# Key loads ahead of value loads: SyncE's load order in a fused delta-rule attention and MLP kernel

## The chip, the cores and the metric

The kernel runs as one program on one core of one Trainium2 chip. The metric is the device time of one execution in microseconds (us), and the number quoted is the median of the timed executions. Beside them stands one execution recorded by the hardware profiler, from which all rows below are taken.

Names of engines in this document: PE is TensorE, DVE is VectorE, ACT is ScalarE, POOL is GpSimd, SP is SyncE. SP computes nothing here; it issues the DMA transfers and waits for semaphores, strictly in the order of its program.

## What is computed

Inputs are q, k and v of shape 4 x 8 x 768 x 48 (batch, heads, sequence, head size), a gate beta, and the weights of two MLP layers. The first part is a delta-rule recurrence over the sequence; layer one mixes the sequence through a low-rank product, layer two through a two-dimensional Fourier transform.

```
k_n = k / (norm(k) + 1e-6)
for t in range(S):
    y[:, :, t] = q_t @ state
    v_old      = state applied to k_n_t
    state      = state + beta_t * outer(k_n_t, v_t - v_old)
x = y, heads side by side (4 x 768 x 384)
u = x + (x^T @ U @ V)^T ;  x = u + relu(u @ w1) @ w2          (layer 1)
u = x + real(fft2(x)) ;    x = u + relu(norm(u) @ w1) @ w2    (layer 2)
```

## The kernel before

**Attention.** The sequence is cut into six chunks of 128 steps. Within a chunk the recurrence is solved in closed form: a triangular 128 x 128 system per head is inverted by block merging in six levels (names z and x in the code), and the old state enters by products. The four batch entries are handled two at a time, so there are NPAIR = 12 pairs, numbered 0 to 11; pair c is chunk c // 2 and batch entries 2 (c % 2) and the next. Within a pair, g = 0, 1 is the batch entry.

The loop is software-pipelined by hand. Each engine has a list called body(s), run for s from -2 to 10, in which it does steps of up to four pairs: the end of pair s - 1, the middle of pair s, the start of pair s + 1 and the key preparation of pair s + 2. The order inside each list is written out and fixed; engines meet only through semaphores. On each engine an instruction that waits holds up all that stand behind it.

**Keys.** The keys of pair c are loaded into k_raw, of which there is one buffer. POOL squares them (squares, L610), DVE sums the squares (square_sums, L955), ACT takes the root (L1213), DVE adds the small constant and takes the reciprocal (L962, L964), and POOL multiplies k_raw by it (normalise, L621), which gives kn. Then k_raw is free again. This happens in body(c - 2). In the same body POOL computes kb, the keys times beta, of the pair before (gated_keys, L646), between the squares and the normalisation; it waits there for PE's state product (update, L1538).

**Other steps named below.** DVE: merge (L855) and first (L928) select elements of two tiles under a mask; first reads first_mask and n_h, both in SBUF; new_state (L896) adds to the state; gram (L913) scales and masks a product from PSUM. POOL: low (L657) subtracts the high part of the right side from v_in; it is done twice for each pair and g. PE: output (L1508, L1512), which for pairs 0 and 1 has no product with the state; old_values (L1469), turn_n (L1585), keys (L1555). For pairs 6 and 7 PE and ACT do a small extra step (middle).

**Loads.** SP's three helpers wait as follows.

- load_keys(pair): until normalise of pair - 1 is done (semaphore s_kn).
- load_queries(pair): until output of pair - 3 is done; there are three buffers (NQ = 3).
- load_values(pair): until low of pair - 2, second time, is done (semaphore s_rlo), for each g; there are two buffers.

Each helper issues two DMAs, one for each g. Values of pair c are first read late in body(c) from pair 2 on, keys of pair c in body(c - 2), queries of pair c at the end of body(c - 2). The loop that the change touches is:

```
            for pair in range(2, NPAIR):
                load_keys(pair)
                load_queries(pair)
                load_values(pair)
```

**After the attention.** The two MLP layers run as a long sequence of steps in which PE multiplies in three parts (L1315 to L1317), with weights staged by SP, ACT and DVE. SP's loads of these stand behind the loop above.

Of the kernel before, what the change touches and what calls it, by code (L numbers as in the profile page):

```python
# [22 lines left out]
NPAIR = NC * B // 2  # L23
# [70 lines left out]
def mirror_u(sp, mem):  # L94
    u, u_mem, half = mem["U"], mem["u_mem"], S // 2
    sp.dma_start(u_mem[0:1], u[half:half + 1]).then_inc(mem["s_spill"], 16)
    sp.dma_start(by_columns(u_mem[1:half], 2), by_columns(u[S - 1:half:-1], 2)).then_inc(mem["s_spill"], 16)
# [99 lines left out]
def network(nc, ctx, x_sb, q_t, q_mid, k, v, beta, cst, mem, weights, side):  # L197
# [185 lines left out]
    def hop_count(c, n):  # L383

        return 6 * c - min(c, 2) - max(0, c - NPAIR + 2) + n - (c < 2)
# [117 lines left out]
    with nc.Block() as block:  # L503

        @block.sync
        def _(sp):
            def load_keys(pair):
                if pair > 0:
                    sp.wait_ge(s_kn, pair)
                for g in range(2):  # L510
                    sp.dma_start(k_raw[:, g],
                                 k[2 * (pair % 2) + g, :, C * (pair // 2):C * (pair // 2) + C, :].rearrange("h p d -> p h d")
                                 ).then_inc(s_k, 16)

            def load_queries(pair):
                for g in range(2):
                    if pair >= NQ:
                        sp.wait_ge(s_c[g], hop_count(pair - NQ, 5))
                    sp.dma_start(kq_t[pair % NQ][:, g, :, 1], q_t[2 * (pair % 2) + g, pair // 2]).then_inc(s_q[pair % NQ], 16)

            def load_values(pair):
                for g in range(2):
                    if pair >= 2:
                        sp.wait_ge(s_rlo[g], 2 * pair - 2)
                    sp.dma_start(v_in[pair % 2][:, g],
                                 v[2 * (pair % 2) + g, :, C * (pair // 2):C * (pair // 2) + C, :].rearrange("h p d -> p h d")
                                 ).then_inc(s_v[pair % 2], 16)
# [11 lines left out]
            load_values(1)  # L539
            sp.dma_start(q_row[:].rearrange("p b a -> p (b a)"), q_mid).then_inc(s_q_row, 16)  # L540
            mirror_u(sp, mem)
            for pair in range(2, NPAIR):
                load_keys(pair)
                load_queries(pair)
                load_values(pair)

            def load(what):

# [1215 lines left out]
```

## Time and profile before

| | us |
|---|---|
| timed runs, median of 3 | 1069.9 |
| timed runs, lowest and highest | 1069.82 and 1073.09 |
| the profiled execution | 1074.34 |
| span of the profiled execution, first to last instruction | 1072.5 |
| PE busy | 1016.9 |
| DVE busy | 545.9 |
| ACT busy | 397.3 |
| POOL busy | 167.9 |

The profiled execution is one more execution of the same program; its span leaves out what lies before the first and behind the last instruction. Attention takes about the first third of the span, the MLP layers the rest. Busy time of PE counts matrix products; loads of its weights run beside them. The mean granted clock of PE over the span is 0.995 of full speed, full speed being 2.4 GHz.

### The profile page before, as it was taken

Reading aid. Unit: us, or ns where it says so; the run is one execution under the profiler, and the core shown is the slowest. Engines: PE = TensorE matmul, PEld = TensorE weight load, DVE = VectorE, ACT = ScalarE, POOL = GpSimd, SP = SyncE. Lnnn points to the kernel's source line nnn. Section 1 sums busy time; section 2 is a strip of 40 time slices with the busy share of each in tenths; the row PEclk is TensorE's granted clock in tenths of the full one; section 3 lists DMA queues with packets and bytes.
Section 4 is the critical chain, followed back from the end, with each engine's and each line's share of the span. In section 5 each row is a group of like instructions: output and inputs, shape, how many; then the busy total and the mean of one; then the engine's idle time right before and its main releaser. Section 6 shows DMA issues by size and latency. Waiting matters only on the chain.

```text
span 1072.5 us, 25901 instructions
## 1 busy us (share of the span) xinstructions
PE 1016.9 (95%) x11250; PEld 958.0 (89%) x11250; DVE 545.9 (51%) x1075; ACT 397.3 (37%) x762; POOL 167.9 (16%) x216
## 2 busy tenths in 40 slices
PE   4888898889999999999999999999999999999998
PEld 3667777778888799999999999999999999999998
DVE  6778777877887742422222343464244333434222
ACT  4766676667777541311111112242112112211211
POOL 7334444444443200000000000000000000000000
PEclk9999999999999999999999999999999999999999
DMA  6122222211221130200000000120100010010001
GB/s 136 32 51 52 52 52 46 48 26 45 52 53 43 52 114 30 74 1 1 1 1 1 2 1 1 56 92 2 35 11 23 9 38 23 1 37 9 23 23 44
DMA packets 80879, 37.26 MB, mean 35 GB/s; under 512 B 53320, under 2 KB 79744, under 8 KB 80768
## 3 DMA queue, kind: packets, MB, share of 16 engines
q1 hardware_dynamic: 80768, 35.61, 12.5%
q8 instruction: 90, 1.47, 0.6%
q14 instruction: 21, 0.17, 0.1%
HBM read 30.89 MB, written 7.13 MB: 35 GB/s over the span
## 4 chain that ended last, share of the span: by engine, by line
PE 80%; issue 7%; ACT 5%; DVE 5%; POOL 2%; DMA 0%; DVEq 0%; SPq 0%; POOLq 0%; ACTq 0%
PE zb L1315 9%; PE zb L1317 9%; PE zb L1316 9%; PE xb L1315 6%; PE xb L1316 6%; PE xb L1317 6%; PE pb L1315 4%; PE pb L1317 4%; PE pb L1316 4%; PE xb L1452 3%; PE pb L1572 3%; PE cb L1496 2%; ACT xi L1146 2%; PE zb L1432 2%; PE cb L1315 1%
## 5 line engine op out<-in xcount | busy, mean ns | idle before, releaser
L760 DVE SCALAR_TENSOR_TENSOR hid_l<-zb,hid_h 128x384 fp32r<-128x384 f32 x192 | 107.0, 557 | 364.8 <-ACT hid_h L1106 364.7
L1106 ACT ACTIVATE hid_h<-zb 128x384 fp32r<-128x384 f32 x192 | 94.4, 492 | 497.0 <-PE zb L1317 497.0
L1315 PE MATMUL zb<-act_h,w1h 128*128 128x384 f32 x576 | 193.2, 335 | 0.0
L1317 PE MATMUL zb<-act_h,w1l 128*128 128x384 f32 x576 | 192.7, 335 | 0.0
L1316 PE MATMUL zb<-act_l,w1h 128*128 128x384 f32 x576 | 192.4, 334 | 0.0
L1315 PE MATMUL xb<-w2h,hid_h 128*128 128x384 f32 x384 | 133.6, 348 | 0.5
L1316 PE MATMUL xb<-w2l,hid_h 128*128 128x384 f32 x384 | 128.7, 335 | 0.0
L1317 PE MATMUL xb<-w2h,hid_l 128*128 128x384 f32 x384 | 128.6, 335 | 0.0
L855 DVE CAST_PREDICATED zi<-merge_mask,zb 128x512 f16<-128x512 uint8 x144 | 99.6, 700 | 33.8 <-PE zb L1432 33.0
L1146 ACT CAST xi<-xb 128x512 f16<-128x512 f32 x144 | 85.6, 595 | 63.7 <-PE xb L1452 61.5
L1315 PEld LDWEIGHTS zb<-act_h,w1h 128*128 128x128 f32 x576 | 108.1, 188 | 0.5
L1316 PEld LDWEIGHTS zb<-act_l,w1h 128*128 128x128 f32 x576 | 108.1, 188 | 0.0
L1317 PEld LDWEIGHTS zb<-act_h,w1l 128*128 128x128 f32 x576 | 108.1, 188 | 0.0
L913 DVE SCALAR_TENSOR_TENSOR nr<-pb,beta_now,gram_mask 128x256 f32<-128x256 f32 x180 | 74.7, 478 | 29.3 <-PE pb L1572 28.0
L733 POOL CAST a_h<-low_rank 97x127 fp32r<-97x127 f32 (+1 forms) x8 | 2.3, 290 | 536.3 <-DVE low_rank L803 536.3
L1315 PEld LDWEIGHTS xb<-w2h,hid_h 128*128 128x128 f32 x384 | 72.2, 188 | 2.7 <-issue 1.6
L1146 ACT CAST xi_t<-xb 128x512 f16<-128x512 f32 x120 | 71.5, 596 | 6.7 <-PE xb L1452 6.7
L1316 PEld LDWEIGHTS xb<-w2l,hid_h 128*128 128x128 f32 x384 | 72.3, 188 | 0.4
L1317 PEld LDWEIGHTS xb<-w2h,hid_l 128*128 128x128 f32 x384 | 72.1, 188 | 0.0
L1317 PE MATMUL pb<-w2h,hid_l 128*128 128x384 f32 x192 | 64.2, 334 | 0.0
L1315 PE MATMUL pb<-w2h,hid_h 128*128 128x384 f32 x192 | 64.2, 334 | 0.0
L1316 PE MATMUL pb<-w2l,hid_h 128*128 128x384 f32 x192 | 64.1, 334 | 0.0
(202 smaller groups left out, 1774.5 us busy)
## 6 DMA issues: line engine op xcount, KB each, us to landing
stage<-moe_w_ch SPq DMA_DIRECT2D x24, 384.0 KB, 3.3
kq_t<-q_t SPq DMA_DIRECT2D x24, 256.0 KB, 3.6
k_raw<-k SPq DMA_DIRECT2D x24, 192.0 KB, 3.5
v_in<-v SPq DMA_DIRECT2D x24, 192.0 KB, 2.8
y_mem<-x_sb SPq DMA_DIRECT2D x12, 192.0 KB, 7.0
out<-x_sb SPq DMA_DIRECT2D x12, 192.0 KB
out<-y_mem SPq DMA_DIRECT2D x8, 192.0 KB
stage<-c_dft_s SPq DMA_DIRECT2D x3, 385.0 KB, 3.0
```

The source lines that it names most:

```text
L760: nc.vector.scalar_tensor_tensor(hid_l[:, f % 2], up_b[f % 2][:, 0:HALF], 0.0, hid_h[:, f % 2], ALU.max, ALU.subtract).then_inc(m_hl, 1)
L855: nc.vector.copy_predicated(blocks_all(zi[:, lv - 1, g], 1 << lv, 1), merge_mask[:, lv - 1].rearrange("p (n b) -> p n b", b=1 << lv), zb[g ...
L913: last = nc.vector.scalar_tensor_tensor(nr[c % NQ][:, g, h], gram_bank(c, g, j, n)[:, 256 * u:256 * u + 256], beta_now[:, c % 2, g, h:h + ...
L1106: nc.scalar.activation(hid_h[:, f % 2], up_b[f % 2][:, 0:HALF], ACT.Relu).then_inc(m_hh, 1)
L1146: nc.scalar.copy(blocks_all(dst, 1 << lv, 1 - n), xb[n][:].rearrange("p (n b) -> p n b", b=1 << lv)).then_inc(s_xev[n], 1)
L1315: nc.tensor.matmul(bank, ah, bh, start=start, stop=False)
L1316: nc.tensor.matmul(bank, ah, bl, start=False, stop=False)
L1317: return nc.tensor.matmul(bank, al, bh, start=False, stop=stop)
L1432: last = nc.tensor.matmul(zb[g][:, 64 * u:64 * u + 64], n_t[:, 2 * (c % 2) + g, u], blocks(x[:, u], 1 << lv, 1), start=True, stop=True)
L1452: last = nc.tensor.matmul(xb[n][:, 64 * u:64 * u + 64], a, b, start=True, stop=True)
L1496: last = nc.tensor.matmul(cb[g][lo:lo + DP, DP * h:DP * h + D], nr[c % NQ][:, g, h, lo:lo + DP], x0[:, g, h], start=True, stop=True)
L1572: last = nc.tensor.matmul(gram_bank(c, g, j, n)[:, 256 * u:256 * u + 256], pair[:, 0], pair.rearrange("p a t -> p (a t)"), start=True, sto ...
```

## The change

Only SP's order of issue changes. Keys and queries of pair 2 are loaded as before; from there on the keys of each pair are issued ahead of the values of the pair before it, and its queries behind them. The helpers and their waits are the same, and so is the number of transfers.

```
-            for pair in range(2, NPAIR):
+            load_keys(2)
+            load_queries(2)
+            for pair in range(3, NPAIR):
                 load_keys(pair)
+                load_values(pair - 1)
                 load_queries(pair)
-                load_values(pair)
+            load_values(NPAIR - 1)
```

So the order was k2 q2 v2 k3 q3 v3 k4 ..., and is now k2 q2 k3 v2 q3 k4 v3 q4 ... k11 v10 q11 v11.

## Rows read from the trace of the kernel before

**Rows 1.** the page's busy times: us (share of span) xinstructions, engine by engine.

```profile
PE 1016.9 (95%) x11250; PEld 958.0 (89%) x11250; DVE 545.9 (51%) x1075; ACT 397.3 (37%) x762; POOL 167.9 (16%) x216
```

**Rows 2.** each engine's busy time by stretch, with granted clock (columns in header).

```profile
125.22:154.66 29.44, 26.04 (x620) 22.62 (x618) 23.42 (x46) 19.89 (x37) 12.68 (x14) 1.00 0.21 47
273.67:300.86 27.19, 25.73 (x620) 22.57 (x618) 22.15 (x46) 19.79 (x37) 12.32 (x15) 1.00 0.23 52
600.00:800.00 200.00, 199.89 (x1156) 196.33 (x1155) 87.70 (x182) 46.88 (x95) 3.00 (x16) 1.00 0.08 26
```

**Rows 3.** waits in bodies 1 to 9: total us, times, longest.

```profile
DVE norms L955 <- POOL k_sq L610: 11.1, 9, 1.9
...
POOL k_sq L610 <- DMA k_raw<-k: 48.6, 9, 5.9
```

**Rows 4.** chain that ended last, body 4: start, us, what.

```profile
148.61 0.92 POOL r_lo L657
149.53 5.88 issue
...
155.45 1.48 POOL k_sq L610
```

**Rows 5.** timeline of POOL and SP: start, us, instruction, count [idle <-releaser].

```profile
131.49 1.72 POOL L621 TENSOR_TENSOR kn<-k_raw,norms 128x768 f32<-128x768 f32 x1 [0.17 <-POOL kb L646]
...
144.65 5.28 SPq L525 DMA_DIRECT2D v_in<-v  x2
149.97 2.43 SPq L511 DMA_DIRECT2D k_raw<-k  x2
```

**Rows 6.** timeline, all engines, body 4.

```profile
156.95 0.95 DVE L955 TENSOR_REDUCE norms<-k_sq 128x16 f32<-128x768 f32 x1 [1.61 <-POOL k_sq L610]
...
157.82 0.73 DVE L928 COPY_PREDICATED x<-first_mask,n_h 128x512 f16<-128x512 uint8 x1
...
159.29 1.47 POOL L646 TENSOR_TENSOR kb<-kn,beta_now 128x768 f32<-128x768 f32 x1 [2.37 <-PE cb L1538]
...
159.40 1.94 DVE L928 COPY_PREDICATED x<-first_mask,n_h 128x512 f16<-128x512 uint8 x1
...
162.00 0.88 PE L1469 MATMUL cb<-state,kq_t 128*64 128x96 f32 x16 [1.61 <-DVE state L896]
```

**Rows 7.** timelines of POOL, DVE and ACT, body 7.

```profile
244.44 1.47 POOL L610 TENSOR_TENSOR k_sq<-k_raw 128x768 f32<-128x768 f32 x1 [5.09 <-DMA k_raw<-k]
248.86 1.52 POOL L646 TENSOR_TENSOR kb<-kn,beta_now 128x768 f32<-128x768 f32 x1 [2.95 <-PE cb L1538]
...
252.84 0.92 POOL L657 TENSOR_TENSOR r_lo<-v_in,r_hi 128x384 bf16<-128x384 f32 x1 [0.67 <-ACT r_hi L1161]
...
244.49 0.68 DVE L855 CAST_PREDICATED zi<-merge_mask,zb 128x512 f16<-128x512 uint8 x1
245.94 0.95 DVE L955 TENSOR_REDUCE norms<-k_sq 128x16 f32<-128x768 f32 x1 [0.77 <-POOL k_sq L610]
...
248.02 0.17 DVE L962 TENSOR_SCALAR norms<-norms 128x16 f32<-128x16 f32 x1
...
248.40 0.68 DVE L928 COPY_PREDICATED x<-first_mask,n_h 128x512 f16<-128x512 uint8 x1
...
247.50 0.23 ACT L1213 ACTIVATE norms<-norms 128x16 f32<-128x16 f32 x1
```

**Rows 8.** line L928 alone, bodies 1 to 6: stretch, busy us (count), clock.

```profile
60.00:238.40 178.40, 16.06 (x12) 0.99 0.21 47
```

**Rows 9.** PE's timeline and busy time by stretch, body 1.

```profile
75.39 0.41 PE L1452 MATMUL xb<-zi,xi_t 128*128 128x64 f16 x8 [2.12 <-DVE zi L855]
...
77.00:79.00 2.00, 2.00 (x24) 1.94 (x21) 1.42 (x3) 0.84 (x2) 0.00 (x0) 0.53 0.00 0
79.00:81.00 2.00, 2.00 (x31) 1.86 (x30) 0.00 (x0) 2.00 (x5) 1.09 (x2) 0.61 0.05 12
```

**Rows 10.** line L913: duration ns min/median/max, first and last start.

```profile
L913 DVE SCALAR_TENSOR_TENSOR nr<-pb,beta_now,gram_mask x180: 472/476/487, 14.8 to 327.8; 128x256 f32<-128x256 f32 x180
```

## The prediction

> **What bounds the kernel now.** I read the page first. TensorE (PE) is busy for 1016.9 us of a span of 1072.5 us, but unevenly [rows 1]. The table by stretch shows how: between 600 and 800 us PE has work for 199.89 of 200 us, while one body of the attention loop around 140 us has 26.04 us of PE work in 29.44 us, and one around 287 us has 25.73 us in 27.19 us [rows 2]. Bodies here are counted by s; the first of these is body 3, the second body 8. They do the same work at the same granted clock (1.00), so 2.25 us of body 3 are waits which body 8 does not have.
>
> The waits by engine name the suspect. In the nine bodies s = 1 to 9 VectorE (DVE) waits 9 times, 11.1 us together, for the squares of the keys (L610 on GpSimd, POOL), and POOL waits 9 times, 48.6 us together, for the keys' DMA ahead of those squares [rows 3]. The chain of waits confirms that this is on the path: in body 4 it goes from POOL's subtraction at 148.61 us (L657) over 5.88 us of "issue", in which it finds no engine at work, to the squares at 155.45 us [rows 4]. The queue of SyncE (SP) shows what fills the 5.88 us. SP issues pair 5's second value load once L657 is done, since that load waits for it; only then, at 149.97 us, does it issue the keys of pair 6 (k_raw), and these have landed when the squares start at 155.45 us [rows 4, 5]. The keys themselves had been allowed much earlier: they wait for the last reader of k_raw, the normalisation L621 of pair 5, which ran from 131.49 to 133.21 us [rows 5]. It is head-of-line blocking: an early load stands behind a late one.
>
> **What the change moves.** No instruction is added or removed. From pair 3 on, the keys of the next pair stand ahead of the values of this pair, so 18 key loads (9 pairs of 2, 192 KB a pair) are issued right behind L621 of the body before. In body 4's terms: two issues of 1 to 2.4 us together from about 133.3 us [rows 5], landed by about 139 us if I allow the same 5.5 us from first issue to squares as today (155.45 - 149.97), and wanted at 149.53 us, when POOL reaches the squares [rows 4]. The margin is 10 us. What is moved past what, on SP: values(n) now stand behind keys(n+1), whose wait ends at 133.2 us, 11 us before the values' own release at 144.65 us [rows 5], so this costs nothing; if that cover were gone, it would be values, needed a whole body later, that are late. queries(n+1) still stand behind values(n) and lose two key issues ahead of them: never later than today. SP has no other work here and POOL's DMA queue is not used. Check and output keep their places, as far as the diff goes: no engine's order but SP's is touched. The order at both ends is the same set of loads: keys and queries of pair 2 come as before, values of pair 11 last.
>
> **Term 1, the wait itself.** With the squares done at 149.53 + 1.47 = 151.0 us, DVE's reduction L955 never waits. That takes away 11.1 us in nine bodies [rows 3], but not all of it reaches what follows. In body 7 DVE waited 0.77 us at L955; yet L962, two steps on, needs ScalarE's (ACT) root L1213, which ran at 247.50 us after ACT's own work and did not wait for DVE. It ends at 247.73 us, so L962 could start at 247.76 us instead of 248.02 us [rows 7]: 0.26 us gained, 0.51 us lost. I apply the 0.51 us to bodies 3 to 9 (3.6 us in all). In bodies 1 and 2 PE's output product is shorter (pairs 0 and 1 have no old state to multiply), so PE and ACT are ahead of DVE there and I take nothing off. Term 1 is 11.1 - 3.6 = 7.5 us.
>
> **Term 2, a stall that the wait brings about.** In body 4 the selection L928 takes 1.94 us at 159.40 us, and in body 7 the same instruction takes 0.68 us at 248.40 us [rows 6, 7]. The difference is POOL: in body 4 kb (L646) started at 159.29 us, 0.11 us ahead of L928, and L928 ends 0.6 us after kb does; in body 7 kb started at 248.86 us, behind L928. In the stretch of bodies 1 to 6 the 12 runs of L928 take 16.06 us [rows 8]. Six of them run clear of kb (0.73 us as at 157.82 us, 4.4 us in all), so the other six take 1.94 us each: blocked in all six, and 6 x (1.94 - 0.68) = 7.6 us. kb is released by PE's product L1538, not by DVE. If DVE comes 1.1 us earlier in body 4, L928 starts at 158.3 us, kb at about 159.0 us as PE gains only a little, and L928 is through before it. The same follows in the other five, by a margin of 0.5 to 0.7 us.
> The Trainium skill has the rule in "SBUF — State Buffer", section "Who interferes with whom": a DVE instruction with two inputs in SBUF and a GpSimd instruction that reads SBUF exclude each other, and the one that starts first holds the ports to its end. By that, the sum keeps term 2 whole; the 1.94 us above agree with it.
>
> Does the path behind follow? PE idles 1.61 us for DVE's state addition in body 4 (L1469 at 162.00 us), and the path goes on through DVE to PE. DVE's wait at L955 is 1.61 us too (156.95 us) [rows 6]. The gain of such a body is then 1.61 - 0.51 + 1.26 = 2.36 us, and 29.44 - 2.36 = 27.08 us; body 8, whose L928 runs clear and which has a small wait left, measures 27.19 us today [rows 2], so the two ways agree to 0.1 us. What is late next is POOL and PE together: in body 7 POOL waited 0.67 us for ACT at L657, so it has 0.4 us to spare after a gain of 0.26 us [rows 7].
>
> **Term 3, the clock in body 1.** PE's granted clock is 0.53 in 77 to 79 us and 0.61 in 79 to 81 us, so mostly 1.2 GHz, after PE had idled 2.12 us for DVE [rows 9]. PE is busy in all of these 4 us; at full clock the same work would take 2 x 0.53 + 2 x 0.61 = 2.3 us. That bounds the cost at 0 and 1.7 us; as some of the work behind also waits for ACT, I take 1.5 us. Body 1 gains most (its wait was the longest, 1.9 us [rows 3]), which closes the gap to about 0.3 us (2.12 us less what DVE gains over PE), so I count the 1.5 us as gained.
>
> **Sum:** 7.5 + 7.6 + 1.5 = 16.6 us. All of it is in the first 325 us; behind it PE is full and everything shifts. The profiled execution took 1074.34 us (its span and 1.8 us around it), which gives 1057.7 us. The timed runs took 1069.82 to 1073.09 us: 4.4 us less at the median. The later part has no waits that vary, but the blocked selections do: L928 missed kb by only 0.11 us in body 4 [rows 6], so key loads that land a few tenths earlier free some bodies of the 1.26 us (four of them would be 5.0 us). So the 4.4 us may be stalls that those runs did not have (then 1057.7 us is right for them as well), or something common to both (then 1069.9 - 16.6 = 1053.3 us). I take the middle, 1055.5 us.
>
> **Rivals.**
> *The selection stays blocked* (chance 0.13). PE's update and with it kb would come earlier by as much as DVE does, so kb still starts first. For it: in body 4 kb started only 0.11 us ahead, which shows how close they are. Against it: body 7, with a wait of 0.77 us left, was clear. Gain 7.5 + 1.5 = 9 us: 1060.9 us.
> *POOL's own chain takes over* (0.12): L1538, kb, kn, L657. kn takes up to 1.72 us [rows 5], and I gave POOL 0.4 us to spare. If it lacks 0.3 us in each of nine bodies the time is 2.7 us higher: 1058.2 us.
> *Nothing to gain* (0.05): the keys' wait is replaced by another of equal length, for instance at queries that now come too late. Against it is their issue order, which only lost work ahead. 1069.9 us.
> *The earlier squares block DVE* (0.04). They move from DVE's idle time to 149.5 to 151.0 us, where DVE feeds PE. Were its gram products L913 (two operands in SBUF beside PSUM) or merges L855 held for 1.47 us, DVE would reach L955 1.47 us late in every body. Bodies 7 to 9 wait some 2.1 us today (0.7 us each, as in body 7), bodies 1 to 6 the other 9.0 us. In bodies 1 to 6 the hold, 8.8 us, about equals that and L928 stays blocked; in bodies 7 to 9 it costs 4.4 us against 2.1 us, and L928 becomes blocked in bodies 7 and 8 (2.5 us): 4.7 us slower, 1074.6 us. In all 9 x hold + 2.5 - 11.1 us, which turns positive at a hold of 0.96 us. Against it: L855 ran 0.68 us at 244.49 us beside squares that started at 244.44 us [rows 7], and the 180 runs of L913 all took 472 to 487 ns [rows 10], although there are 16 or so of them in every body and POOL is busy 12.68 of body 3's 29.44 us [rows 2].
> By the same page's rule the two operands of L913 in SBUF would make it wait, which would bring the 1074.6 us about; the trace does not agree, by the 487 ns at most.
>
> **Numbers.** My forecast has 0.66. The first two rivals lie inside or near its range, 1052 to 1062.5 us, whose low end is 1053.3 us less 1.3 us for the runs' scatter, and whose high end adds to 1060.9 us half of the doubt about the timed runs. A change under 0.3% (3.2 us) can't be told from none; faster 0.91, same 0.05, slower 0.04.
>
> **What would show it.** Right: L610 never waits for k_raw from pair 3 on; the wait of L955 for L610 is gone; none of the 18 L928 of bodies 1 to 9 above 1 us; the key loads issued within 1 us of L621's end; bodies of 27.1 us; no half clock near 77 us. Wrong: an L928 of 1.9 us, a body above 27.5 us without a middle product, a PE wait for kn, or L913 or L855 longer while the squares run.

## The result and the profile after

| | before | after |
|---|---|---|
| timed runs, median | 1069.89 us (4 runs, 1069.82 to 1073.09) | 1057.94 us (4 runs, 1057.25 to 1058.53) |
| profiled execution | 1074.34 us | 1058.11 us |
| its span | 1072.5 us | 1056.3 us |
| a body of the attention loop | 29.44 us (body 3), 29.43 us (body 4) | 27.08 us (body 3), 27.09 us (body 4) |

The ratio of the times is 0.9881 (95% interval 0.9862 to 0.99). The medians differ by 12.0 us, the profiled executions by 16.2 us. Lines behind SP's loop are three higher in the changed file: the squares are L613, kb is L649, the sum of squares L958, L962 is now L965, the selection L931, the merge L858, the state product L1541, the old values L1472.

The waits in bodies 1 to 9, DVE first and then POOL, answer to [rows 3]. Columns are the total in us, how many times, and the longest.

```profile
DVE zi L858 <- PE zb L1435: 26.3, 36, 1.2
DVE nr L916 <- PE pb L1575: 17.6, 18, 3.0
DVE norms L965 <- ACT norms L1216: 1.3, 7, 0.2
...
POOL kb L649 <- PE cb L1541: 62.0, 8, 8.1
POOL r_lo L660 <- ACT r_hi L1164: 51.5, 27, 4.0
```

DVE no longer waits for the squares, and POOL no longer for the keys' DMA; both rows are gone from the lists. What POOL waited for ahead of the squares it now waits behind them, at kb for PE's state product: 62.0 us against 20.3 us in the same eight bodies. That idle time costs nothing. A new small wait is DVE's for ACT's root, 1.3 us over 7 bodies. Of the 0.51 us a body that term 1 held back, 0.39 us are this wait and one of 0.20 us for PE, both visible in the timeline of DVE in body 4, which answers to [rows 6]:

```profile
146.38 0.95 DVE L958 TENSOR_REDUCE norms<-k_sq 128x16 f32<-128x768 f32 x1
147.24 0.74 DVE L931 COPY_PREDICATED x<-first_mask,n_h 128x512 f16<-128x512 uint8 x1
148.17 0.69 DVE L858 CAST_PREDICATED zi<-merge_mask,zb 128x512 f16<-128x512 uint8 x1 [0.20 <-PE zb L1435]
149.05 0.17 DVE L965 TENSOR_SCALAR norms<-norms 128x16 f32<-128x16 f32 x1 [0.19 <-ACT norms L1216]
149.26 0.25 DVE L967 RECIPROCAL norms<-norms 128x16 f32<-128x16 f32 x1
149.43 0.68 DVE L931 COPY_PREDICATED x<-first_mask,n_h 128x512 f16<-128x512 uint8 x1
150.01 1.45 DVE L899 TENSOR_TENSOR state<-state,cb 48x192 f32<-48x192 f32 x4
```

The sum of squares starts right behind the merge before it, and the second selection (149.43 us) takes 0.68 us, not 1.94 us. On POOL and PE at the same place:

```profile
139.73 0.92 POOL L660 TENSOR_TENSOR r_lo<-v_in,r_hi 128x384 bf16<-128x384 f32 x1 [3.98 <-ACT r_hi L1164]
140.61 1.47 POOL L613 TENSOR_TENSOR k_sq<-k_raw 128x768 f32<-128x768 f32 x1
150.15 1.48 POOL L649 TENSOR_TENSOR kb<-kn,beta_now 128x768 f32<-128x768 f32 x1 [8.07 <-PE cb L1541]
151.80 1.48 POOL L624 TENSOR_TENSOR kn<-k_raw,norms 128x768 f32<-128x768 f32 x1 [0.17 <-POOL kb L649]
...
151.19 0.88 PE L1472 MATMUL cb<-state,kq_t 128*64 128x96 f32 x16
```

The squares follow L660 without a gap (before, 5.92 us lay between), kb starts 0.72 us behind the selection, and PE's old values L1472 run without a wait (1.61 us in [rows 6]). SP's queue answers to [rows 5]; the two key loads of pair 6 are the ones at 126.22 us:

```profile
126.22 1.00 SPq L511 DMA_DIRECT2D k_raw<-k  x2
135.77 5.27 SPq L525 DMA_DIRECT2D v_in<-v  x2
141.71 6.44 SPq L519 DMA_DIRECT2D kq_t<-q_t  x2
```

They are issued 0.03 us behind the end of the normalisation on POOL and 14.4 us ahead of the squares. The values are issued when their own wait ends, as before.

By stretch, body 1 where the clock had been half, and the body that begins at 145.78 us, answer to [rows 9, 2]. Columns are stretch, length, busy time of PE, PEld, DVE, ACT and POOL with their instructions, granted clock, DMA share and GB/s:

```profile
75.00:77.00 2.00, 2.00 (x43) 1.73 (x41) 0.73 (x2) 2.00 (x5) 1.19 (x3) 1.00 0.95 190
77.00:79.00 2.00, 2.00 (x63) 1.77 (x60) 1.62 (x4) 1.06 (x3) 2.00 (x3) 1.00 0.02 4
...
145.78:172.87 27.09, 25.71 (x620) 22.58 (x618) 22.29 (x46) 19.80 (x37) 12.42 (x14) 1.00 0.23 52
```

Body 4 takes 27.09 us, with 25.71 us of PE work, and PE's granted clock is 1.00 from 77 to 79 us, where it was 0.53.

### The profile page after: what moved, and what is told of

Read it like the earlier page. It is cut to its first block, busy times and chain, and to the rows that moved or that the text cites. A ratio compares the mean times of both kernels' runs of the same rounds, so it can differ in the third digit from the quotient of the medians.

```text
span 1056.3 us, 25901 instructions
## 1 busy us (share of the span) xinstructions
PE 1014.6 (96%) x11250; PEld 957.1 (91%) x11250; DVE 538.8 (51%) x1075; ACT 396.2 (38%) x762; POOL 166.3 (16%) x216
## 4 chain that ended last, share of the span: by engine, by line
PE 91%; ACT 5%; DVE 2%; issue 1%; DMA 0%; POOL 0%; DVEq 0%; SPq 0%; ACTq 0%
PE zb L1318 9%; PE zb L1320 9%; PE zb L1319 9%; PE xb L1318 6%; PE xb L1319 6%; PE xb L1320 6%; PE xb L1455 5%; PE pb L1575 5%; PE pb L1318 4%; PE pb L1320 4%; PE pb L1319 4%; PE zb L1435 3%; PE cb L1499 2%; ACT xi L1149 2%; PE cb L1515 2%; PE cb L1511 2%
## 5 line engine op out<-in xcount | busy, mean ns | idle before, releaser
L858 DVE CAST_PREDICATED zi<-merge_mask,zb 128x512 f16<-128x512 uint8 x144 | 99.7, 702 | 35.5 <-PE zb L1435 34.7
L916 DVE SCALAR_TENSOR_TENSOR nr<-pb,beta_now,gram_mask 128x256 f32<-128x256 f32 x180 | 74.7, 478 | 28.0 <-PE pb L1575 26.6
```

The lines of the kernel that those rows point to most:

```text
L858: nc.vector.copy_predicated(blocks_all(zi[:, lv - 1, g], 1 << lv, 1), merge_mask[:, lv - 1].rearrange("p (n b) -> p n b", b=1 << lv), zb[g ...
L916: last = nc.vector.scalar_tensor_tensor(nr[c % NQ][:, g, h], gram_bank(c, g, j, n)[:, 256 * u:256 * u + 256], beta_now[:, c % 2, g, h:h + ...
```

## The experiments

Each batch was timed in the same rounds as the kernel before. Its medians there were 1070.79 us (e1 to e4), 1070.76 us (e5 to e8) and 1071.24 us (e9, e10).

### e1: the kernel before, once more

No edit.

> The kernel before once more, to see whether the 4.4 us between its profiled execution (1074.3 us) and its median (1069.9 us) are stalls of the same kind. Theory A (the stalls vary with the landing of the keys): an execution of about 1069.9 us shows two to four of the six blocked L928 (1.94 us) clear of kb at 0.68 us, and the wait of L955 on L610 falls from 11.1 us to some 10 us; the rest of the span is the same within 0.5 us. Theory B (something common to all kernels): six L928 are blocked whatever the time, and the difference lies in another stretch of the span. Time: 1069.8 to 1074.4 us under both.

Measured: 1069.94 us median of 10 runs (1067.26 to 1075.3), ratio 0.9992 (0.9975 to 1.0009). The profiled execution took 1068.88 us, 5.5 us less than the first one. Its waits, and line L928 over the stretch of bodies 1 to 6, to be compared with [rows 3, 8]:

```profile
DVE norms L955 <- POOL k_sq L610: 9.6, 9, 1.9
...
60.00:238.40 178.40, 12.28 (x12) 0.99 0.23 51
```

12.28 us for 12 runs is 3.8 us less than the 16.06 us before: three of the six were clear. With 1.5 us less at L955 that is 5.3 us of the 5.5 us. Theory A holds for these two executions. Two bodies of this execution side by side, body 1 and body 4, on DVE and on POOL:

```profile
71.08 1.95 DVE L928 COPY_PREDICATED x<-first_mask,n_h 128x512 f16<-128x512 uint8 x1
...
156.64 0.69 DVE L928 COPY_PREDICATED x<-first_mask,n_h 128x512 f16<-128x512 uint8 x1
...
70.97 1.48 POOL L646 TENSOR_TENSOR kb<-kn,beta_now 128x768 f32<-128x768 f32 x1 [2.37 <-PE cb L1538]
...
156.91 1.72 POOL L646 TENSOR_TENSOR kb<-kn,beta_now 128x768 f32<-128x768 f32 x1 [2.76 <-PE cb L1538]
```

In body 1 kb started 0.11 us before the selection: the selection took 1.95 us, kb its 1.48 us. In body 4 the selection started 0.27 us before kb: it took 0.69 us, and kb took 1.72 us. The loser's time contains its wait, and either can be the loser.

### e2: the port freed, the wait kept

```
                 pool.wait_ge(s_bnow, c + 1)
                 pool.wait_ge(s_kn, c + 1)
+                if c >= 2:
+                    pool.wait_ge(s_first[1], c + 1)
```

> Old load order; only kb (L646 on POOL) waits in addition for the second selection L928 of its body, so it can't start ahead of it. Theory (two separate terms): L955 still waits about 11 us for the squares, no L928 is above 1 us, and the profiled execution is 6 x 1.26 = 7.6 us below 1074.3 us, so 1066.7 us; the timed median is 1066 to 1067 us. Rival (the block is a shadow of the wait: what DVE loses at L928 was slack anyway): no gain, 1069.9 us. Rival (kb on time matters more): kb starts 0.8 us later, kn and PE's keys with it, and the time is above 1069.9 us.

Measured: 1064.68 us (1063.28 to 1065.17), ratio 0.9927 (0.991 to 0.9944): 6.1 us below the kernel before at the medians, and below the 1066 to 1067 us expected. The profiled execution took 1064.66 us, 9.7 us below the first of before. From it DVE's wait, the stretch of bodies 1 to 6 for L930 (here the selection), the clock around 77 us, PE's wait there, and PE's wait for the state addition in body 5 (L1471, in the kernel before L1469):

```profile
DVE norms L957 <- POOL k_sq L610: 11.3, 9, 2.0
...
60.00:235.00 175.00, 8.47 (x12) 1.00 0.24 53
...
77.00:79.00 2.00, 2.00 (x40) 1.58 (x40) 0.86 (x3) 1.51 (x4) 2.00 (x4) 1.00 0.05 12
79.00:81.00 2.00, 1.73 (x54) 1.52 (x50) 0.94 (x4) 1.54 (x4) 1.40 (x3) 1.00 0.00 0
...
73.46 0.41 PE L1454 MATMUL xb<-zi,xi_t 128*128 128x64 f16 x8 [0.84 <-DVE zi L857]
...
182.28 0.88 PE L1471 MATMUL cb<-state,kq_t 128*64 128x96 f32 x16 [0.34 <-DVE state L898]
```

The wait for the squares is whole (11.3 us), no selection is held (8.47 us for 12), and that is 7.6 us less than in the first profiled execution of before, where all six were held. I had left out that the half clock of body 1 goes with it: PE idles 0.84 us where it idled 2.12 us, and the clock is 1.00 from 77 to 81 us. 7.6 + 1.5 = 9.1 us of the 9.7 us, and body 1 began 0.75 us earlier (65.58 us for 66.33 us). At the medians block and clock together are worth less, 6.1 us; that fits executions of the kernel before with fewer than six selections held, as in e1. So the block is a term of its own, and both rivals fall. The distance to the changed order in the same rounds (e3) is 6.6 us at the medians: this is term 1 by itself.

### e3: the keys between the two value loads

```
-            for pair in range(2, NPAIR):
+            load_keys(2)
+            load_queries(2)
+            for pair in range(3, NPAIR):
+                load_values(pair - 1, (0,))
                 load_keys(pair)
+                load_values(pair - 1, (1,))
                 load_queries(pair)
-                load_values(pair)
+            load_values(NPAIR - 1)
```

The second argument of load_values says for which g it issues.

> The keys of the next pair are issued between the two value loads of this pair, about 5 us ahead of where they were, and 11 us behind where the change puts them. Theory (only that the squares are done before DVE's L955 counts): the keys land at about the time at which POOL reaches the squares, POOL may wait up to 1 us for them, L955 does not wait, no L928 is blocked, and the time is that of the change, 1057 to 1059 us. Rival (the earlier the better): half of the gain, some 1064 us.

Measured: 1058.11 us (1058.1 to 1058.69), ratio 0.9869 (0.9854 to 0.9885): the time of the change. In body 4 the queue of SP and the squares on POOL:

```profile
135.47 0.37 SPq L525 DMA_DIRECT2D v_in<-v  x1
135.88 1.27 SPq L511 DMA_DIRECT2D k_raw<-k  x2
140.37 0.37 SPq L525 DMA_DIRECT2D v_in<-v  x1
...
140.29 1.48 POOL L614 TENSOR_TENSOR k_sq<-k_raw 128x768 f32<-128x768 f32 x1
```

The keys are issued 4.4 us before the squares instead of 14.4 us, and that is enough. POOL waited for them in three bodies, 2.4 us together, and DVE in none. It isn't the distance that counts but which side of DVE's sum the squares end on.

### e4: the keys behind the queries

Against the changed order:

```
             for pair in range(3, NPAIR):
-                load_keys(pair)
                 load_values(pair - 1)
                 load_queries(pair)
+                load_keys(pair)
             load_values(NPAIR - 1)
```

> Values of pair n, queries of n+1, then keys of n+1: the keys now stand behind the second query load as well, which waits for the output product at 156.1 us in body 4's terms. Theory (the body's length follows the landing of the keys one for one once it is late): keys land at 161.5 to 162.5 us instead of 155.4 us, L962 starts 6.6 us later, kb is through before L928 starts so the 1.26 us block is gone: 5.3 us more in each of bodies 1 to 6, 7.4 us in each of 7 to 9, 54 us together: 1115 to 1130 us. Rival (other engines have slack that takes up part of it): below 1100 us.

Measured: 1130.43 us (1129.07 to 1131.88), ratio 1.0543 (1.0523 to 1.0563): 59.6 us slower, a little beyond the sum of 54 us and just outside the stated range for the median. PE near the start of body 4, and the granted clock (third from the end) by stretch:

```profile
180.34 0.88 PE L1541 MATMUL cb<-x,kb 128*48 128x48 f32 x16 [6.10 <-ACT x_sb L1174]
...
182.43 1.04 PE L1588 MATMUL pb<-ident_h,n_h 128*128 128x128 f16 x8
...
166.00:199.00 33.00, 25.52 (x578) 22.30 (x575) 20.85 (x42) 19.11 (x35) 11.83 (x13) 0.90 0.18 42
182.00:184.00 2.00, 2.00 (x32) 1.80 (x31) 1.91 (x6) 1.47 (x3) 1.83 (x2) 0.58 0.03 8
```

The theory lacked the clock again: PE idles 6.10 us here and 5.9 to 7.6 us in the other bodies, and then works at the lower level for some time (0.58 in the mean from 182 to 184 us; eight transpositions take 1.04 us at 182.43 us, 0.61 us in the changed kernel), so the granted clock is 0.90 over a stretch as long as a body. Body 4 is 34.57 us long. The block is gone, but not in the way expected, with kb through before the selection: the selection starts 0.2 us ahead of kb and takes 0.68 us, and kb is held, 1.77 us in each body.

### e5: the selection behind the state additions

The changed order of loads, and on DVE:

```
-                first(s + 1, 1)
                 new_state(s - 1, 0)
                 new_state(s - 1, 1)
+                first(s + 1, 1)
```

> The changed load order; on DVE the second selection L928 is put behind the two state additions, so it starts 1.45 us later than in the changed kernel, when kb (L646) is already running on POOL. No wait for the squares. Theory (who starts first holds the other, whatever DVE waited for before): L928 starts some 0.7 us after kb in bodies 1 to 8 and takes about 1.4 us instead of 0.68 us, the merge behind it is 0.7 us late in each of 8 bodies, at most 6 us together less what earlier state additions give back: 1059 to 1064 us. Rival (the block only comes with the wait for the squares): all L928 at 0.7 us, 1058 us or a little less.

Measured: 1064.85 us (1064.72 to 1066.83), 7.1 us above e8 (the changed kernel once more) in the same rounds, and just outside the stated range. DVE in body 4 and in body 9, which has no kb, and POOL in body 4:

```profile
152.77 1.17 DVE L931 COPY_PREDICATED x<-first_mask,n_h 128x512 f16<-128x512 uint8 x1
...
295.78 0.75 DVE L931 COPY_PREDICATED x<-first_mask,n_h 128x512 f16<-128x512 uint8 x1
...
151.86 1.48 POOL L649 TENSOR_TENSOR kb<-kn,beta_now 128x768 f32<-128x768 f32 x1 [8.07 <-PE cb L1541]
153.50 1.73 POOL L624 TENSOR_TENSOR kn<-k_raw,norms 128x768 f32<-128x768 f32 x1 [0.17 <-POOL kb L649]
```

No wait for the squares, and the block is back: the selection starts 0.91 us behind kb and takes 1.15 to 1.17 us in all eight bodies that have a kb. Body 4 is 27.86 us, 0.77 us longer, and eight such bodies 6.2 us. Not all of this is the block: in body 9, without a kb, the selection runs clear in the same new place (0.75 us), and the body is still 0.36 us longer than the changed kernel's. So the move itself costs 0.36 us and the block 0.4 us of the 0.77 us. Bodies 1 to 9 are 6.5 us together. The rest, some 0.6 us, lies behind body 9, and its cause is open. The block comes back with the order of the two starts alone, with all waits for the squares gone, so the rival falls.

### e6: only the first pair

```
-            for pair in range(2, NPAIR):
+            load_keys(2)
+            load_queries(2)
+            load_keys(3)
+            load_values(2)
+            load_queries(3)
+            load_values(3)
+            for pair in range(4, NPAIR):
```
with the old order inside the loop.

> Only the keys of pair 3 are moved ahead (of the values of pair 2); all later loads in the old order. It isolates body 1 with its stretch at half clock. Theory: wait 1.9 us + block 1.26 us + clock 1.5 us = 4.6 us below the kernel before: about 1066 us at the median, and the granted clock is 1.00 from 70 to 80 us. Rival (the half clock there has another cause than PE's idle time): 3.1 us, 1067.5 us, and the clock still falls near 75 us.

Measured: 1063.33 us (1062.76 to 1065.84), ratio 0.9934 (0.9908 to 0.996): 7.4 us below the kernel before, more than either side expected. For body 1 itself the trace is clear. DVE's line of sums in bodies 1 and 2, the selection and kb in body 6, and the clock:

```profile
67.14 0.95 DVE L961 TENSOR_REDUCE norms<-k_sq 128x16 f32<-128x768 f32 x1
...
93.72 0.95 DVE L961 TENSOR_REDUCE norms<-k_sq 128x16 f32<-128x768 f32 x1 [1.13 <-POOL k_sq L616]
...
207.18 0.68 DVE L934 COPY_PREDICATED x<-first_mask,n_h 128x512 f16<-128x512 uint8 x1
...
207.19 1.97 POOL L652 TENSOR_TENSOR kb<-kn,beta_now 128x768 f32<-128x768 f32 x1 [2.49 <-PE cb L1544]
...
77.00:79.00 2.00, 2.00 (x64) 1.83 (x64) 1.66 (x4) 1.05 (x3) 2.00 (x4) 1.00 0.00 0
79.00:81.00 2.00, 1.74 (x49) 1.59 (x50) 1.18 (x2) 1.35 (x3) 1.35 (x2) 1.00 0.04 8
```

From one start of the sum to the next, without the waits in front: 93.72 - 1.13 - 67.14 = 25.45 us. In the first execution of before it was 30.08 us (the same two instructions). 4.63 us: the expected 4.6 us, and the clock stays at 1.00. The rest is in the bodies that I had not touched: only one selection of theirs was held in the profiled execution (five in the first one of before, two in e1), with waits of 0.59 to 1.24 us. In body 6 the selection came first by 0.01 us, and kb was the one that was held, 1.97 us. Whether moving one load changes when the later ones land, or whether these four runs were lucky, isn't settled; the interval of the ratio is wide.

### e7: the norms into the idle time

The changed order, and for pairs 3 on: POOL's squares ahead of the body's last L657 (L660 there), DVE's sum ahead of the merge of level 4, ACT's root at the start of its body.

```
                 low(s - 1, 0, 1)
+                if s + 2 >= 3:
+                    squares(s + 2)
                 low(s - 1, 1, 1)
...
                 gram(s + 2, 1, 0, 1)
+                if s + 3 >= 3:
+                    square_sums(s + 3)
                 merge(s + 1, 4, 0)
...
             def body(s):
+                if s + 2 >= 3:
+                    root(s + 2)
                 x_part(s, 4, 0, 0)
```

> The changed load order, and for pairs 3 on the norms are moved into idle time that the early keys open: POOL squares ahead of the last L657 of the body (it idles 4 us there), DVE sums ahead of the merge of level 4 (it idles 1.15 us there), ACT takes the root at the start of its body (it idles 1.4 us there). Theory (the body is now PE's, with ACT's root 0.12 us in the way of the output copy that PE's state product waits for): 0.1 to 0.2 us less in each of nine bodies, 1056 to 1057.5 us. Rival (nothing of this is on the path any more): the time of the changed kernel within 0.3 us. Rival (the sum misses its slot and delays the merge): up to 0.9 us a body more, 1060 to 1066 us.

Measured: 1055.62 us (1055.05 to 1056.09), ratio 0.9854 (0.9835 to 0.9873). e8 in the same rounds is 1057.73 us, so this is 2.1 us better than the change, a little more than expected, and their ranges don't overlap. DVE and PE around one body:

```profile
139.62 0.94 DVE L961 TENSOR_REDUCE norms<-k_sq 128x16 f32<-128x768 f32 x1
140.86 0.69 DVE L861 CAST_PREDICATED zi<-merge_mask,zb 128x512 f16<-128x512 uint8 x1 [0.29 <-PE zb L1444]
...
144.95 0.75 DVE L934 COPY_PREDICATED x<-first_mask,n_h 128x512 f16<-128x512 uint8 x1
146.75 0.69 DVE L861 CAST_PREDICATED zi<-merge_mask,zb 128x512 f16<-128x512 uint8 x1 [1.04 <-PE zb L1444]
...
147.53 0.95 PE L1550 MATMUL cb<-x,kb 128*48 128x48 f32 x32
...
152.09 0.65 PE L1444 MATMUL zb<-x,n_t 128*128 128x64 f16 x16
```

The sum (139.62 us) fills most of the gap ahead of the merge; that wait is 0.29 us instead of 1.15 us, and the merge is on time. From the merge at 140.86 us to the same one of the next body it is 26.85 us, 0.24 us less than 27.09 us. On PE the state product takes 0.95 us (1.05 us in the changed kernel) and the two level-1 products 0.65 us (0.79 us). DVE now idles 1.04 us further on.

### e8: the changed kernel, once more

No edit.

> The changed kernel once more, in the same rounds as the others: 1057.3 to 1058.5 us, with less scatter than the kernel before, since no wait hangs on the landing of a load.

Measured: 1057.73 us (1057.22 to 1058.27), ratio 0.9874 (0.9855 to 0.9893). Eight runs of the changed kernel in two sessions lie within 1.3 us; the kernel before spread over 8 us, from 1067.26 to 1075.3 us, in the ten runs of e1 alone.

### e9 and e10: which part of e7

In e9 ACT's root stays between the two output copies, the rest is as in e7.

> As e7_norm_early, but ACT's root stays between the two output copies. Theory (e7's 0.24 us a body are 0.10 us at PE's state product, which the root delayed, and 0.14 us at the level-1 products, which DVE's merge delayed): this kernel keeps the second part only, or, if the root holds DVE's L965 back again, nothing: 1056.4 to 1057.8 us, so 0.9 us or more above e7. Rival (the root is free): the same as e7, 1055.6 us.

Measured: 1057.16 us (1056.75 to 1058.27), 1.5 us above e7 and 1.4 us above e10 in the same rounds, in the range expected. The trace shows the second of the two cases expected, "nothing": body 4 takes 27.10 us, as in the changed kernel, against 26.85 us in e7; DVE's L968 (in the changed kernel L965) waits 0.19 us for the root again, and PE's state product takes 1.05 us. So in bodies 3 to 9 all of e7's gain hangs on the root, 0.2 us of ACT between two copies that PE waits for; squares and sums moved without it gain nothing there.

In e10 DVE's two instructions behind the root go ahead of the merge of level 5:

```
                 first(s + 1, 0)
+                if s + 2 >= 3:
+                    one_over_norms(s + 2)
                 merge(s, 5, 1)
```

> As e7_norm_early, and DVE's two small instructions after the root are put ahead of the merge of level 5, where DVE idles 1.04 us in e7. Theory (PE no longer waits for DVE in this stretch, so DVE's time is free): within 0.5 us of e7, 1055.1 to 1056.1 us. Rival (DVE still ends the stretch): another 0.3 us a body, 1053 us.

Measured: 1055.72 us (1054.22 to 1056.15), e7 within 0.1 us. So those two instructions of DVE are not on the path in e7. What is, beyond PE's own order, wasn't tried.

## Why the prediction was right, and which terms were off

**The head-of-line wait.** As predicted, step by step: the keys go out 0.03 us behind the normalisation, the squares never wait, the sum never waits. (A load is 192 KB, so a pair is 384 KB, not 192 KB; the sum doesn't use it.) Term 1 was put at 7.5 us. e2 against e3 gives 6.6 us at the medians. Body by body it agrees better: bodies 1 to 9 of e2's trace are together 7.8 us longer than the changed kernel's, for 11.3 us of waits. The 0.51 us held back is in it: e2's bodies 3 to 9 are longer by DVE's wait less 0.50 to 0.53 us, bodies 1 and 2 by the whole wait and 0.08 us. The difference between 7.8 and 6.6 us is the start: body 1 of e2 began at 65.58 us, of the changed kernel at 66.85 us (three other traces lie between), and I have no cause for it. Behind body 9 the traces of before, e2 and the changed kernel are alike within 0.02 us.

One reading in the prediction was a coincidence. It took PE's idle time of 1.61 us ahead of L1469 in body 4 as DVE's wait of 1.61 us passed on. PE idled 1.61 us there in each of bodies 2 to 6, where DVE had waited 0.99 to 1.62 us, and in e2, with waits of 0.70 to 1.96 us and no selection held, at most 0.36 us. That idle time came from the held selection; the price of the wait came out right all the same.

**The block.** Right, and shown apart from the wait in both directions: e2 removes it alone (6.1 us at the medians, with the clock that hangs on it), and e5 brings it back alone (0.4 us of its 0.77 us a body). The selection was forecast at 158.3 us and kb at about 159.0 us in body 4's terms. They came 3.65 and 4.37 us behind the merge that begins the body, which is 158.31 and 159.03 us: a lag of 0.72 us, just above the 0.5 to 0.7 us stated. The rival that the selection stays blocked fell with it.

The 0.11 us by which kb had led was not by itself the margin. kb led by 0.09 to 0.13 us in all six bodies, whether DVE had waited 0.99 or 1.86 us, because with a longer wait kb came later too (4.38 us behind the start of body 5 with 1.33 us, 4.63 us in body 4 with 1.61 us). In bodies 3 to 6 of before, e1 and e6 the selection was held where DVE had waited 1.33 us or more, and clear where it had waited 1.24 us or less. By an estimate from these, body 4 needed its squares 0.3 to 0.4 us earlier: the "few tenths" of the prediction.

**The floor.** Body 4 was forecast at 27.08 us and is 27.09 us. The rival that POOL's own chain takes over fell: POOL waited 0.47 us for ACT at L660 in body 4 (to spare after the gain the estimate was 0.4 us), and kn took 1.48 us, since no selection runs beside it.

**The clock.** Right in size (bounds 0 and 1.7 us, 1.5 us taken), though no run measures it by itself: e6 finds 4.63 us for a body where 4.6 us was the sum with it. What the prediction's step did not say is that the block alone, not the wait, made PE's idle time long enough here: e2 keeps the wait and has no half clock.

**The step that missed** is the last one, from the profiled execution to the timed runs. The sum was 16.6 us and the profiled executions differ by 16.2 us; the changed kernel also started later by 0.5 us (POOL's kn of body 0 at 45.92 us instead of 45.40 us), where no load had been moved, so bodies 1 to 9 gained 16.7 us. For the 4.4 us between the profiled execution of before and its median I took the middle of "stalls that those runs did not have" and "common to both". e1 speaks for the first: 5.3 of the 5.5 us between two profiled executions of the same kernel are three blocks and 1.5 us of wait. The runs behind the median of 1069.9 us have no trace of their own, so for them it is inferred. The term of 4.4 us should have been taken whole, which gives 1057.7 us, where 1057.94 us was measured; half of it made 2.2 of the 2.4 us by which 1055.5 us is too low. The times of before could have pointed to it: the four executions known at the prediction span 4.5 us (1069.82 to 1074.34), as much as the difference in question.

**The slower rival** fell: L916's 180 runs are 478 ns in the mean after as before and 486 ns at most, and the merges 702 ns (700 ns before). Ahead of body 4 the squares began at 140.61 us beside the last of four L916, which took 1.66 us together, as four do at 144.21 us without them. So the trace doesn't bear out that these instructions are held by POOL. Of L913's two operands in SBUF one, beta_now, is a single value a partition, so it is open whether the rule for two inputs bears on it at all.

## What to carry to other kernels

On a queue that is served in order, put each load by when its wait ends, not by when its data are used: here a load whose wait ended 11 us earlier stood behind one needed a body later. When a wait goes, look at what started late because of it: about half of this gain was an instruction of DVE that lost a race with one of POOL, with what hung on it, and a change of some tenths of a microsecond turns such a race. The lead in the trace is not the margin if both sides hang on the same wait. And where executions of a kernel lie some microseconds apart, count its stalls in two traces before subtracting a gain from the median: the profiled one may have had more of them.

## What the runs showed of the hardware

- A masked selection of DVE with mask and source in SBUF and a POOL product that reads SBUF exclude each other; the first to start runs at its own speed (0.68 us, 1.48 us) and the other takes longer, up to 1.97 us each (the selection in before, kb in e6). The Trainium skill, "SBUF — State Buffer", section "Who interferes with whom", says so of instructions with two inputs in SBUF, and every trace here in which the two met agrees. DVE's products with one operand from PSUM (L913, L855) were not held, whatever POOL did: 487 ns and 758 ns at most in the trace of before.
- Keys of the same size took 4.2 to 5.5 us from first issue to the start of the squares, within one execution (before, bodies 1 to 9). Nothing in the traces says why. That this is what made the kernel before scatter fits the runs (1.3 us over eight where no stall hangs on the landing, 8 us over the ten of e1 where some do), but no run varied the landing by itself.
- PE's granted clock fell to its lower level after idle times of 2.12 us (before, body 1; PE was busy for 1.22 us from 73 to 77 us) and 6.10 us (e4, body 4), and not after 0.84 us in the same place (e2; busy for 2.87 us from 73 to 77 us) nor after 1.61 us (before, body 3, 1.00 over the body).
